# Attention in front of two mixing layers: another order of emptying the result and of loading, on one core

## The edit

The result of a duo is weighed one slot later (`LAG_PV` 5 for 4). ScalarE copies it out in the slot that bears the number `d + 4`, where before it was `d + 5`; in ScalarE's order this stands behind the exponentials of that slot, and waits for the weighing at the head of TensorE's next slot. GpSimd does `rest_x` at the head of its slot, VectorE inverts behind both `mask_max` of its slot. The splitting of w_theta moves from slots 4 to 6 to slots 9 to 11, and the first whole row block and turns move by a slot. k and q of a pair are loaded with one DMA each over 128 partitions; the same bytes. The queries of pair 0 are issued by ScalarE. v of a pair is issued after k and q of the next pair.

```diff
-        LAG_TURN, LAG_PV = 3, 4
+        LAG_TURN, LAG_PV = 3, 5
+        LAG_ROUND_X = 4
...
+            def load_v(n):
+                b, p = n // NPAIR, n % NPAIR
+                sp.dma_start(v_sb[b][:, p], v[b, p]).then_inc(v_in[n], 16)
...
-                    for a in range(2):
-                        rows = slice(a * DH, (a + 1) * DH)
-                        sp.dma_start(k_in[rows, n, t0 * KT:t1 * KT],
-                                     kT[b, p][rows, a, t0 * KT:t1 * KT]).then_inc(done, 16)
-                        sp.dma_start(q_in[rows, n, t0 * P:t1 * P],
-                                     qT[b, p][rows, a, t0 * P:t1 * P]).then_inc(done, 16)
-                if n == 0:
-                    sp.dma_start(eye_f[:], eye).then_inc(eye_in, 16)
-                sp.dma_start(v_sb[b][:, p], v[b, p]).then_inc(v_in[n], 16)
+                    for to, src, w in ((k_in, kT, KT), (q_in, qT, P))[0:2 if n else 1]:
+                        cols = slice(t0 * w, t1 * w)
+                        sp.dma_start(to[:, n, cols],
+                                     src[b, p][0:DH, :, cols].rearrange("r a c -> a r c")).then_inc(done, 16)
 
             load_pair(0)
+            sp.dma_start(eye_f[:], eye).then_inc(eye_in, 16)
+            load_pair(1)
+            load_v(0)
             if n_sink:
                 sp.wait_ge(sink_zero, 1)
                 sp.dma_start(v_sink[0:4 * n_sk], v_sinks).then_inc(sink_in, 16)
-            load_pair(1)
+            load_pair(2)
+            load_v(1)
             load_chunk(0)
             load_chunk(1)
-            for n in range(2, PAIRS):
+            for n in range(3, PAIRS):
                 load_pair(n)
+                load_v(n - 1)
+            load_v(PAIRS - 1)
...
@@ GpSimd @@
             for sl in range(DUOS + LAG_PV + 1):
+                if sl > LAG_PV:
+                    rest_x(sl - LAG_PV - 1)
                 if 1 <= sl <= DUOS:
                     normalise_duo(sl - 1)
-                if sl == DUOS + 1:
+                if sl == DUOS:
                     whole_x(0)
-                if sl > LAG_PV:
-                    rest_x(sl - LAG_PV - 1)
...
@@ ScalarE @@
+            for t0, t1, done in ((0, FIRST, qk_first), (FIRST, NS, qk_in[0])):
+                cols = slice(t0 * P, t1 * P)
+                act.dma_start(q_in[:, 0, cols],
+                              qT[0, 0][0:DH, :, cols].rearrange("r a c -> a r c")).then_inc(done, 16)
+
...
-                if sl in (4, 5):
-                    split_hi(act, first["theta"] + sl - 4)
-                if sl == DUOS + LAG_PV:
+                if sl in (9, 10):
+                    split_hi(act, first["theta"] + sl - 9)
+                if sl == DUOS + LAG_TURN:
                     act.wait_ge(normed, DUOS)
                     whole_turns(0)
-                if sl > LAG_PV:
-                    round_x(sl - LAG_PV - 1)
+                if 0 <= sl - LAG_ROUND_X < DUOS:
+                    round_x(sl - LAG_ROUND_X)
...
@@ VectorE @@
+                if sl < DUOS:
+                    mask_max(2 * sl + 1)
                 if 1 <= sl <= DUOS:
                     invert(sl - 1)
-                if sl in (5, 6):
-                    split_lo(dve, first["theta"] + sl - 5)
-                if sl < DUOS:
-                    mask_max(2 * sl + 1)
+                if sl in (10, 11):
+                    split_lo(dve, first["theta"] + sl - 10)
...
@@ TensorE @@
-                    pe.wait_ge(qk_first, 64)
+                    pe.wait_ge(qk_first, 32)
                 else:
-                    pe.wait_ge(qk_in[n], 64)
+                    pe.wait_ge(qk_in[n], 32)
```

## The program it belongs to

```python
def _attn_ref(q, k, v, n_sink, window):
    scores = scale * np.matmul(q, k.transpose(0, 1, 3, 2))
    keep = is_sink | in_window            # rel = query - key, 0 <= rel < 128, or key < 4
    scores = np.where(keep, scores, -1000000000.0)
    scores = scores - np.max(scores, axis=-1, keepdims=True)
    a = np.exp(scores)
    a = a / (np.sum(a, axis=-1, keepdims=True) + 1e-09)
    return np.matmul(a, v)
...
    x = np.ascontiguousarray(attn_out.transpose(0, 2, 1, 3)).reshape(B, S, H * D)
    x = _moe_ref(x=x, **moe_kwargs)       # theta = x @ w_theta, sines, token and channel mixing
    return _moe2_ref(x=x, **moe2_kwargs)  # FFTs, normalisation, MLP
```

## The kernel as it stood

| | |
|---|---|
| median of 3 runs | 646.0 us (642.06 to 647.45) |
| profiled execution: its own time | 643.43 us |
| its span in the trace | 641.7 us |
| busy over the span | PE 580.9 us (91%), DVE 299.3 (47%), ACT 202.3 (32%), POOL 196.3 (31%) |
| chain that ended last | PE 77%, DVE 10%, ACT 6%, issue 3%, DMA 2% |

### Profiler output for the unedited kernel

One profiled execution on the slowest core, in us unless ns is written; L12 is line 12 of the kernel. 1 busy time (PEld: TensorE's weight loads), 2 busy tenths in 40 slices (PEclk: granted clock), 3 DMA queues, 4 the chain that ended last, 5 costly groups with the idle time before them and its releaser, 6 DMA issues.

```text
span 641.7 us, 8950 instructions
## 1 busy us (share of the span) xinstructions
PE 580.9 (91%) x3551; PEld 490.6 (76%) x3551; DVE 299.3 (47%) x618; ACT 202.3 (32%) x457; POOL 196.3 (31%) x193
## 2 busy tenths in 40 slices
PE   5576656669999999999899999999999999999998
PEld 2454545558888888899898988888888888888886
DVE  4666566597755744459877941113211122211112
ACT  4456565455332522232423533332110112111110
POOL 7366667574324332206320545440000000000000
PEclk8879899989999999999899999999999999999999
DMA  7997000012110000203100233320100000100001
GB/s 157 272 230 214 2 2 2 2 55 93 57 59 1 2 0 2 83 10 121 34 1 1 73 125 99 99 66 1 66 1 0 1 0 1 66 0 1 0 1 65
DMA packets 10297, 33.11 MB, mean 52 GB/s; under 512 B 1408, under 2 KB 1792, under 8 KB 10240
## 3 DMA queue, kind: packets, MB, share of 16 engines
q1 hardware_dynamic: 10256, 32.54, 18.0%
HBM read 29.39 MB, written 3.15 MB: 51 GB/s over the span
## 4 chain that ended last, share of the span: by engine, by line
PE 77%; DVE 10%; ACT 6%; issue 3%; DMA 2%; SPq 1%; POOL 0%; POOLq 0%; DVEq 0%
PE banks L966 75%; ACT e_sb L558 3%; DVE x L760 2%; DMA q_in<-qT 1%; DVE e_sb L717 1%; ACT x_t L567 1%; DVE x L756 1%; ACT x_hi L564 1%; PE banks L1048 1%; DVE bn L870 1%; DMA stage_mlp<-w 1%; DVE fold_lo L831 1%; PE banks L1121 1%; SPq L395 1%; DVE x_lo L824 1%
## 5 line engine op out<-in xcount | busy, mean ns | idle before, releaser
L949 DVE SCALAR_TENSOR_TENSOR h_lo<-banks,h_hi 128x512 fp32r<-128x512 f32 x48 | 33.2, 692 | 199.8 <-ACT h_hi L690 199.8
L690 ACT ACTIVATE h_hi<-banks 128x512 fp32r<-128x512 f32 x48 | 28.7, 598 | 212.1 <-PE banks L966 212.1
L966 PE MATMUL banks<-w_hi,h_hi 128*128 128x512 f32 x192 | 75.7, 394 | 0.0
L966 PE MATMUL banks<-un_hi,w_hi 128*128 128x512 f32 x192 | 75.2, 392 | 0.4 <-DVE un_lo L901 0.4
L966 PE MATMUL banks<-un_lo,w_hi 128*128 128x512 f32 x192 | 75.0, 391 | 0.0
L966 PE MATMUL banks<-w_lo,h_hi 128*128 128x512 f32 x192 | 74.9, 390 | 0.0
L966 PE MATMUL banks<-un_hi,w_lo 128*128 128x512 f32 x192 | 74.8, 390 | 0.0
L966 PE MATMUL banks<-w_hi,h_lo 128*128 128x512 f32 x192 | 74.8, 390 | 0.0
L558 ACT ACTIVATE e_sb<-e_sb,negmax 128x260 f32<-128x260 f32 (+1 forms) x96 | 46.6, 486 | 51.6 <-DVE negmax L717 51.5
L303 POOL TENSOR_TENSOR w_lo<-stage_mlp,w_hi 128x512 fp32r<-128x512 f32 x32 | 41.1, 1310 | 61.3 <-ACT w_hi L289 61.3
L717 DVE CUSTOM_DVE_ANT_0 e_sb<-banks,mask 128x260 f32<-128x260 f32 (+1 forms) x96 | 35.0, 403 | 42.4 <-PE banks L966 42.4
(11 more groups left out here) (134 smaller groups left out, 1226.8 us busy)
## 6 DMA issues: line engine op xcount, KB each, us to landing
stage_mlp<-w SPq DMA_DIRECT2D x16, 512.0 KB, 3.5
v_sb<-v SPq DMA_DIRECT2D x8, 576.0 KB, 21.0
stage<-w_tok SPq DMA_DIRECT2D x6, 768.0 KB, 4.2
out<-u SPq DMA_DIRECT2D x12, 256.0 KB, 2.1
k_in<-kT SPq DMA_DIRECT2D x14, 198.0 KB, 16.6
q_in<-qT SPq DMA_DIRECT2D x14, 192.0 KB, 18.4
stage<-dft_s SPq DMA_DIRECT2D x3, 768.0 KB, 4.4
stage<-w_theta SPq DMA_DIRECT2D x2, 512.0 KB, 12.7
```

The costliest lines, as they stand in the source:

```text
L690: nc.scalar.activation(h_hi[:, g % 3], bank[UP_BANK[g % 3]][:], ACT.Relu).then_inc(hhi_done, 1)
L949: nc.vector.scalar_tensor_tensor(out=h_lo[:, g % 3], in0=bank[UP_BANK[g % 3]][:], scalar=0.0, in1=h_hi[:, g % 3].bitcast(F32), op0=ALU.max ...
L966: return pe.matmul(o, lhsT, rhs, start=start, stop=stop, skip_group_check=True)
```

## Expected

Attention was taken as bound by a closed loop between in-order engines, none of them full. 646 - 22.7 (loop opened) + 2 (drain, denser engines) - 7 (earlier start) = 618.3, stated as 620 us, range 610 to 632.

## Measured

New time over old: 1.0698, so slower.

The kernel after took 690.16 us (689.53 to 690.9, four runs) where the kernel before, on the same chip, took 646.73: ratio 1.0698, 95% interval 1.0638 to 1.0757, slower. The profiled execution has a span of 687.8 us for 641.7, so the trace holds the whole loss, 46.1 us.

The account below looks back on a forecast made before the run.

Parts of the forecast that it names:

- the merged loads move at the pace of the halves: Attention loads: with two issues per pair, first queries issued by about 4 us and landing at 10 to 12; transfer time unstated.
- The start, 7 us forecast: Attention start: PE idles until 18.50 us for pair 1's queries; fewer, reordered issues start duo 3 about 7 us earlier.
- The slots, 20.7 us forecast net: Attention duos 3 to 24: opened loop cuts 4.58 to 3.5 us a duo, 22.7 us, less 2.
- the 3.5: Attention period per duo after the change: busiest engine POOL 2.99 us, with waits between in-order engines taken as 3.5 us.
- The 2 us for the end: Taken off the slots' gain: 2 us for one more duo to drain and engines slowing each other when denser.
- one loop: Attention: ACT's exps, x_hi and x_t, PE's next duo, DVE's masking; 4.43 us a duo, opened by rounding one duo earlier.
- The way to the other side that was named: Attention: ACT's wait for weighing closes a new loop of 4.6 us or more, values come late; about 650 us.
- the chance of 0.02 for slower: Whole kernel: slower 0.02, within 1% 0.04, faster by over 1% 0.94.

## Afterwards

### Why the prediction was wrong

The forecast was 620 us, faster by 4%; the kernel took 690.2 against 646.7, slower by 7%.

**The step that failed: that the merged loads move at the pace of the halves.** The prediction counted issues ("with two issues per pair ... they should be issued by about 4 us and land at 10 to 12") and took the transfer itself to be the same, because the bytes are. It is not. The merged DMA reads its source as 2 heads of 64 rows of columns, and with 2 in the slowest dimension only 2 of the 16 DMA engines worked: share 0.13, two packets under way at a time and 47 GB/s from 28 to 34 us, where the kernel before had all of them busy at 246 GB/s. With three other layouts of the same bytes, whose slowest count was 2, 4 and 16, the share was 0.13, 0.27 and 1.03 and the kernel took 691.1, 630.5 and 604.4 us. This is the main cause of the outcome: TensorE's wait for k and q grew from 6.3 to 76.0 us. With the loads put back into halves and all else of the change kept, the kernel took 605.0 us; with the loads merged and nothing else changed from the kernel before, 696.3 us.

**How it set the time.** A pair's k and q are 396 and 384 KB, 0.80 MB; at the 50 GB/s measured while nothing else was moved (47 to 53) that is 16.0 us, and 0.59 MB of values at the rate of all engines (246 GB/s) 2.4 more: an estimate of 18.4 us. Measured were 18.9 us a pair with the new slots and 18.7 with the old ones, over the 14.1 that the engines took before. The first scores of pair 1 started at 37.1 us, where the forecast had its queries land at 10 to 12. 18.6 us at the start and 6 x 4.8 later, less 2.3 at the end of the attention, are the 45.3 us by which the next stage starts later.

**The start, 7 us forecast.** With the loads in halves most of it comes: beside the new slots with the old loads, pair 1's scores start at 12.0 us in place of 17.2, and the span falls by 5.6 us (608.8 to 603.2). Pair 1 ahead of the values and the two queues were right together (no run parts them); only the merging was not.

**The slots, 20.7 us forecast net.** The prediction took the period from 4.58 to 3.5 us a duo over 21 duos (22.7 us) and gave 2 back for the end. The direction was right, the size too small. With the old loads and the new slots the kernel took 610.6 us, a span 32.9 us shorter, and the period was 3.04 us a duo. The term that was off is the 3.5: it put 0.5 us on top of the busiest engine's 2.99 us a duo for waits between engines. With the new slots and the loads over 128 rows the chain shows 8.85 us for three duos in mid-attention, 2.95 a duo, and TensorE, VectorE and GpSimd are busy 19.1 to 19.9 of 20 us (first the chain: start us, us, what; then the stretch: us, busy us and instructions of PE, PEld, DVE, ACT, POOL, then PEclk, DMA share, GB/s):

```profile
47.94 2.83 PE banks L977 x32
...
56.79 2.83 PE banks L977 x32
```

```profile
40.00:60.00 20.00, 19.14 (x262) 14.21 (x258) 19.32 (x81) 17.75 (x68) 19.88 (x27) 1.00 0.14 42
```

The 2 us for the end were about right (one profile of each): from pair 7's first scores to the end it was 538.7 us before and 536.9 with the slots alone, 1.9 less, where three duos at 1.39 us less would have made it 4.2 less.

**The mechanism of the slots, told with one loop where there were three.** The prediction says that rounding a duo earlier relative to its weighing opens the loop. The earlier rounding alone leaves a period of 4.04 us a duo (633.9 us), by its trace through turning, unpacking and weighing; the later weighing alone leaves the first loop (4.43, 639.5 us); both together close a third one through GpSimd's `x_lo` (4.31, 638.3 us). Only with `x_lo` ahead of the normalising as well did it take 612.0 us. The change had all three parts. That the forecast gain from the slots came at all was in part luck, since the prediction did not weigh the place of `x_lo` in GpSimd's order.

**The way to the other side that was named** (a new loop of 4.6 us and late values, 650 us) was not the one: with the loads in halves all of the change's slots and its late values together took 605.0 us. A load whose shape costs DMA engines was not considered, so the chance of 0.02 for slower was far too small: the diff rewrote every load of the stage, and its transfer time was the one term with no row behind it.

### What to carry to other kernels

Before DMAs are merged, look at what each side counts in its slowest dimension, not only at bytes and issues; 2 heads ahead of 64 rows here left 2 of 16 engines, and a layout with 128 rows in front kept the single DMA and was the fastest (602.3 us). A DMA share that stands flat at a small fraction of the engines (an eighth here, 0.13) while an engine waits for data is the mark of it. And when one wait is taken out of a pipeline of in-order engines, list the other cycles of about the same length: periods of 4.43, 4.31 and 4.04 us a duo lay side by side here. The later weighing alone, the earlier rounding alone and the two together brought 1 to 2%; with `x_lo` ahead of the normalising it was 5%.

### What the runs showed of the hardware that was not expected

- A transfer on few engines also holds its queue. With the merged loads SyncE's issue of a pair's queries took 8.3 to 9.8 us in all seven cases, and that of the values behind it 7.6 to 8.6 us in six of eight, though up to 16 and more packets are under way once the values move; in the kernel before most issues took 0.6 us or less and the longest 2.2. That the issue waits for room in the queue of the 2 engines fits its length, but was only argued.
- With all engines busy the rate still differed. From 24 to 34 us the kernel with one DMA over 128 contiguous rows moved 402 GB/s, the one with halves of 64 partitions 226 GB/s, at the same share of about 1. Halves read from the contiguous layout gave 231 GB/s (20 to 40 us), so the interleaving isn't the reason; but 16 blocks of 8 rows into 128 partitions gave 255 GB/s (24 to 34 us), so the 64 partitions alone aren't either. The cause stays open. It was worth 2.6 us here (605.0 to 602.3), where the engines were busy 19 of 20 us. The Trainium skill (DMA: Bandwidth & Descriptors, Rules for kernel authors) advises one transfer over 128 partitions rather than two over disjoint halves; the traces agree in direction, by 402 to 226 GB/s, as long as the source's slowest count keeps all engines at work.

The kernel with one DMA over 128 contiguous rows, then the one with halves, DMA view of 24 to 34 us:

```profile
DMA packets 1192, 4.02 MB, mean 402 GB/s; under 512 B 132, under 2 KB 132, under 8 KB 1190
```

```profile
DMA packets 723, 2.26 MB, mean 226 GB/s; under 512 B 119, under 2 KB 119, under 8 KB 722
```

The packets are about as large in both (3.4 and 3.1 KB on average), so a packet took longer in halves. In the traces the median packet of over 2 KB took 135 ns over 128 contiguous rows, 265 ns in halves and 220 ns with 16 blocks, but 121 ns in the kernel after (28 to 34 us), where only 2 engines worked. The slow merged load was slow by the number of its engines and not by its packets.
